# Order of the side work behind the last batch, and three steps of the first pairs, in a kernel of attention and two expert layers

## The edit

It moves steps within the hand-written orders; no step is added, dropped or altered.

- Behind the last batch: the splits of w_in2(3) go from chunks 130 and 131 to 131 and 132, the sums of w_in2(5) from 138 to 139 and its splits from 139 and 140 to 140 and 141. The first two sums of x go from 132 to 136, the last two from 136 to 137, the splits of x's blocks 0 to 3 from 136 and 137 to 137 and 138.
- On SP: the second two blocks of x are loaded at step 129 instead of 128, the x of the last batch is stored at 135 instead of 129, w_in2(5) is loaded at 131 instead of 130 and w_in2(6) at 138 instead of 134.
- On PE, ahead of pair 4: `scores2(3)` and its wait go before the last quarter of chunk 3.
- On ACT, pair 5: `exp2(3)` goes behind `copy_t1(4)`.
- On DVE, pair 7: `at_mix(1)` and `at_low_part(1, 0)` go ahead of three of the pair's four subtractions.

```diff
-MIX_TAIL = {126: 2, 129: 3, 133: 4, 138: 5}
-SPLIT_TAIL = {127: (2, 0), 128: (2, 1), 130: (3, 0), 131: (3, 1), 134: (4, 0), 135: (4, 1), 139: (5, 0), 140: (5, 1)}
-MIX_X_TAIL = {132: (0, 1), 136: (2, 3)}
-X_TAIL = {136: (0, 1), 137: (2, 3), 141: (4, 5), 142: (6,)}
+MIX_TAIL = {126: 2, 129: 3, 133: 4, 139: 5}
+SPLIT_TAIL = {127: (2, 0), 128: (2, 1), 131: (3, 0), 132: (3, 1), 134: (4, 0), 135: (4, 1), 140: (5, 0), 141: (5, 1)}
+MIX_X_TAIL = {136: (0, 1), 137: (2, 3)}
+X_TAIL = {137: (0, 1), 138: (2, 3), 141: (4, 5), 142: (6,)}
...
-                if gc in (126, 128):
-                    for i in ((0, 3), (2, 1))[gc // 2 - 63]:
+                if gc in (126, 129):
+                    for i in ((0, 3), (2, 1))[gc // 3 - 42]:
                         load_x_block(0, i)
-                if gc == 129:
+                if gc == 135:
                     store_x(B - 1)
-                if gc == 130:
+                if gc == 131:
                     sp.wait_ge(low_done, 2 * NPAIRS)
                     for i in range(4):
                         sp.wait_ge(left_out[i], 16 * NPAIRS // 4)
                     load_w_in2(5)
-                if gc == 134:
+                if gc == 138:
                     load_w_in2(6)
...
             second_d(3, 2)
-            second_d(3, 3)
             pe.wait_ge(mb_ready, 2)
             scores2(3)
+            second_d(3, 3)
...
-                if b == 0 and q == 5:
-                    exp2(3)
...
                 if b + 2 < B and q == 5:
                     copy_t1(nxt + 2)
+                    if b == 0:
+                        exp2(3)
                     copy_t1(nxt + 3)
...
                 if b == 0 and q == 7:
                     back2(3)
+                    at_mix(1)
+                    at_low_part(1, 0)
                 for i in range(1, 4):
                     minus_pair(p, i)
...
-                if b == 0 and q == 7:
-                    at_mix(1)
-                    at_low_part(1, 0)
```

## The program it belongs to

```python
def _attn_ref(q, k, v, p):                    # 8 batches, 8 heads, 576 tokens, head size 64, 32 packed rows
    scale = 1.0 / np.sqrt(q.shape[-1])
    def sm_attn(qq, kk, vv):
        s = scale * np.matmul(qq, kk.transpose(0, 1, 3, 2))
        s = s - np.max(s, axis=-1, keepdims=True)
        a = np.exp(s)
        a = a / (np.sum(a, axis=-1, keepdims=True) + 1e-09)
        return np.matmul(a, vv)
    p_packed = sm_attn(p, k, v)
    return sm_attn(q, p_packed, p_packed)

def _moe_ref(x, w_in, w_out):                 # 4608 tokens, 512 wide, 2048 hidden
    h = x @ w_in
    g = h - np.tanh(h)
    return g @ w_out

def _moe2_ref(x, w_in, w_out, s, b):
    h = x @ w_in
    r = np.maximum(h, 0.0)
    g = s * (r * r) + b
    return g @ w_out
```

## The kernel as it stood

| | us |
|---|---|
| median of 3 runs | 1437.34 (1435.67 to 1437.86) |
| the profiled execution | 1435.06 |
| its span | 1433.3 |
| PE busy | 1417.7 (99%) |
| DVE busy | 955.2 (67%) |
| ACT busy | 698.1 (49%) |
| share of PE in the chain that ended last | 94% |
| granted clock of TensorE, mean | 0.999 |

### One profiled run, no edit

The page is one execution under the profiler, slowest core; times in us unless marked ns, Lnnn a source line. Parts: engine busy times, 40 slices in busy tenths (PEclk is TensorE's granted clock), DMA queues, the critical chain, the costliest instruction groups (busy, mean ns, idle before and its releaser), DMA issues.

```text
span 1433.3 us, 23055 instructions
## 1 busy us (share of the span) xinstructions
PE 1417.7 (99%) x8414; PEld 1159.0 (81%) x8414; DVE 955.2 (67%) x1718; ACT 698.1 (49%) x1366; POOL 43.1 (3%) x38
## 2 busy tenths in 40 slices
PE   8999999999999999999999999999999999999999
PEld 6777878787878878887898888888888888888887
DVE  7787878787878778776567554845567455754553
ACT  4776666667666665754334122722246223632243
POOL 1130000000000000000000000000000000000000
PEclk9999999999999999999999999999999999999999
DMA  9888778787876756579697554765556644756135
GB/s 343 283 292 270 254 261 266 238 278 241 275 255 224 258 189 224 186 268 329 226 342 287 202 199 166 280 240 194 206 214 243 253 163 176 279 218 244 59 132 191
DMA packets 130815, 338.63 MB, mean 236 GB/s; under 512 B 26000, under 2 KB 47632, under 8 KB 126096
## 3 DMA queue, kind: packets, MB, share of 16 engines
q1 hardware_dynamic: 130560, 337.09, 66.9%
q10 hardware_dynamic: 144, 0.07, 0.0%
HBM read 282.59 MB, written 54.53 MB: 235 GB/s over the span
## 4 chain that ended last, share of the span: by engine, by line
PE 94%; DMA 2%; DVE 2%; ACT 1%; issue 0%; SPq 0%; ACTq 0%; DVEq 0%
PE banks L307 27%; PE banks L308 26%; PE banks L309 26%; PE banks L842 4%; PE banks L844 4%; PE banks L843 4%; PE banks L673 2%; DMA w_in_ring<-w_in 1%; PE banks L632 1%; PE banks L654 1%; DMA w_out_ring<-w_out_parts_scratch 1%; PE banks L688 1%; DMA x_operands_raw<-x1T_scratch 0%; PE banks L640 0%; DMA x_operands_wide_raw<-x1T_scratch 0%
## 5 line engine op out<-in xcount | busy, mean ns | idle before, releaser
L307 PE MATMUL banks<-g_high,w_out_ring 128*128 128x512 f32 x1152 | 459.3, 399 | 4.4 <-DMA w_out_ring<-w_out_parts_scratch 3.5
L308 PE MATMUL banks<-g_low,w_out_ring 128*128 128x512 f32 x1152 | 451.9, 392 | 0.0
L309 PE MATMUL banks<-g_high,w_out_ring 128*128 128x512 f32 x1152 | 449.6, 390 | 0.0
L307 PEld LDWEIGHTS banks<-g_high,w_out_ring 128*128 128x128 f32 x1152 | 216.5, 188 | 73.8 <-issue 35.5
L1305 ACT ACTIVATE g<-g,small 128x512 f32<-128x512 f32 x144 | 117.4, 815 | 295.8 <-DVE g L1796 295.1
L309 PEld LDWEIGHTS banks<-g_high,w_out_ring 128*128 128x128 f32 x1152 | 216.8, 188 | 47.9
L308 PEld LDWEIGHTS banks<-g_low,w_out_ring 128*128 128x128 f32 x1152 | 216.9, 188 | 34.9
L309 PE MATMUL banks<-x_operands_wide,w_in_first 128*128 128x512 f32 x448 | 174.3, 389 | 0.0
L307 PE MATMUL banks<-x_operands_wide,w_in_first 128*128 128x512 f32 x448 | 174.3, 389 | 0.0
L308 PE MATMUL banks<-x_operands_wide,w_in_first 128*128 128x512 f32 x448 | 174.3, 389 | 0.0
L1800 DVE TENSOR_TENSOR g_low<-g,g_high 128x512 fp32r<-128x512 f32 x144 | 98.9, 688 | 48.8 <-ACT g_high L1309 48.8
(11 more groups left out here) (190 smaller groups left out, 2073.4 us busy)
## 6 DMA issues: line engine op xcount, KB each, us to landing
w_out_ring<-w_out_parts_scratch SPq DMA_DIRECT2D x272, 512.0 KB, 4.1
w_in_first<-w_in_operands_scratch SPq DMA_DIRECT2D x28, 1792.0 KB, 7.3
w_in_ring<-w_in SPq DMA_DIRECT2D x32, 1024.0 KB, 7.3
kT<-k_T SPq DMA_DIRECT2D x16, 576.0 KB, 5.9
qT<-q_T SPq DMA_DIRECT2D x16, 576.0 KB, 8.3
x1T_scratch<-out_store SPq DMA_DIRECT2D x9, 1024.0 KB, 5.6
v_rows<-v_rows SPq DMA_DIRECT2D x8, 1024.0 KB, 6.5
w_out_parts_scratch<-w_out_ring SPq DMA_DIRECT2D x16, 512.0 KB, 5.3
```

The source lines that it names most:

```text
L307: nc.tensor.matmul(out, high, rhigh, start=first, stop=False)
L308: nc.tensor.matmul(out, high, rlow, start=False, stop=False)
L309: return nc.tensor.matmul(out, low, rhigh, start=False, stop=last)
```

## Measured

The edit hardly moved the run time (-0.46%).

| | before | after |
|---|---|---|
| median, us | 1437.34 | 1430.12 (1430.00 to 1431.03, 5 runs) |
| the profiled execution | 1435.06 | 1430.01 |
| its span | 1433.3 | 1428.2 |
| PE busy | 1417.7 | 1417.1 |
| granted clock, mean | 0.999 | 1.000 |

The ratio is 0.9954 with the interval 0.9939 to 0.9968: faster by 0.46%. The forecast was 1430.2. The median agrees with it, but the two profiled executions differ by only 5.05 us where the sum said 7.18.

A forecast was written before the change was run, and what follows sets the result against it. PE bounds the kernel (busy 99% of the span), so only its stops or slow stretches can be won. 5.34 + 0.69 + 0.45 + 0.70 = 7.18 us takes the median from 1437.34 to 1430.2; range 1428.0 to 1433.8.

The forecast's parts named there:

- pair 4: First pairs: PE's stop for move_p1(4) on ACT goes, as scores2(3) comes three matmuls earlier: -0.69 us.
- pair 5: First pairs: PE's stop for copy_t1(4), which stands behind exp2(3) on ACT, goes: -0.45 us.
- pair 8: First pairs: PE's stop for at_low_part(1, 0) on DVE, behind pair 7's subtractions, goes: -0.70 us.
- chunk 134: Second product behind the last batch: PE's stop for late weights, standing and lower clock, goes: -5.34 us.
- chunk 140: Behind the last batch: weights queued behind the moved store land 1.2 us before PE needs them; cost 0.
- signs that the prediction had named as wrong: First matmul of chunk 138 or 140 DMA-released, tail clock under 0.9, or ACT/DVE line before pairs 4, 5, 8.
- SP's times: Behind the last batch: weights of chunk 134 asked for at 651.6, landing at 657.2 to 658.9, ahead of 659.6.
- a small stop: Rival: contention in the store's queue stops PE about 1.5 us at chunk 140, giving 1431.7; chance 0.11.
- The rule on the rate: HBM-to-SBUF limit of about 358 GB/s: four transfers before chunk 140 take 7.3 us, margin about 0.4 us.
- The rule on the order of completion: Completion is not in issue order; if chunk 140's weights overtook the store, the rival of a small stop falls away.
- each stop is taken over by what comes next: Rival: the first-pair edits bring nothing, the next ACT or DVE step taking over each stop: 1432.0, chance 0.10.
- The two halves: Edits behind the last batch, 5.34 us, and in the first pairs, 1.84 us, added to 7.18 us.

The follow-up runs named there:

- experiment 3: Kernel before with only the sums and splits of x moved later, store of x still at 129: median 1433.25 us, ratio 0.9978.
- experiment 4: Kernel before with only the last batch's store of x moved from step 129 to 135: median 1433.96 us, ratio 0.998.
- experiment 1: Kernel before with all the edits behind the last batch and none in the first pairs: median 1431.70 us, ratio 0.996.
- experiment 6: Changed kernel with at_mix(1) and at_low_part(1, 0) put back behind pair 7's subtractions: median 1430.00 us, ratio 0.9956.
- experiment 7: Changed kernel with exp2(3) put back ahead of copy_t1(4) on ACT: median 1430.22 us, ratio 0.9953.
- experiment 12: Changed kernel run and profiled once more, unaltered: median 1430.14 us, ratio 0.9953.
- experiment 5: Changed kernel with the last batch's store of x moved from step 135 to 141: median 1428.58 us, ratio 0.9943.
- experiment 9: Changed kernel with the store of x at 141 and at_high_part(1, 2) behind move_p1 of pair 8: median 1428.65 us, ratio 0.9945.
- experiment 2: Kernel before with only the first-pair edits on PE, ACT and DVE: median 1436.25 us, ratio 0.9998.
- experiment 8: Changed kernel with store at 141, at_high_part(1, 2) behind move_p1(8), and pair 5's cast high_w_out1(8) behind copy_t1(4): median 1428.51 us, ratio 0.9943.
- experiment 11: Changed kernel with the second two blocks of x loaded at step 132 instead of 129: median 1435.60 us, ratio 0.9994.
- experiment 10: Changed kernel with store at 141, at_high_part(1, 2) behind move_p1 of pair 8, and high_w_out1(8) behind tanh_pair(5, 2): median 1427.84 us, ratio 0.9939.

## Looking back

### Why the prediction was right, and where it was not

| step of the sum | forecast | trace after | trace again |
|---|---|---|---|
| ahead of pair 4 | 0 | 0.0 | 0.3 |
| pair 4 | 0.69 | 0.71 | 0.68 |
| pair 5 | 0.45 | -0.13 | 0.56 |
| pair 8 | 0.70 | 0.34 | 0.35 |
| chunk 134 | 5.34 | 5.41 | 4.9 |
| chunk 140 | 0 | -0.9 to -1.0 | -0.7 to -0.8 |
| layer 2 | 0 | -0.3 | -0.1 |
| whole span | 7.18 | 5.05 | 5.86 |

(Both traces against the one of the kernel before.)

The forecast was met in the median, and in part by luck: the sum was 2.1 us too large in the trace, and the last point below says what made up for it. Of the signs that the prediction had named as wrong, two came: the first matmul of chunk 140 is released by a DMA, and an ACT line stands in front of PE in pair 8.

- **The stop of chunk 134** went as the sum had it, 5.41 against 5.34, the low clock included. Experiments 3 and 4 bear out both causes that were read out of the earlier trace rows, the hold on DVE and the 1 MB store in front of the weights: without the hold the stop falls from 3.50 to 2.12, and without the store it goes, but comes back at 140 with 2.29. That is why both edits were needed, which the forecast assumed and did not argue.
- **SP's times** held: left block at 649.41 and weights at 650.76, where the forecast of 651.6 less the 0.9 won before gives 650.7. The weights landed at 657.11, inside the forecast. The blocks of x covered their sums.
- **Chunk 140** is the term that was mis-sized. I called it the narrowest place, with 1.2 us to spare, and put 0 in the sum and 0.11 on a small stop. It came, at 0.89, and not by chance: all five traces with the new tables and the store at 135 have it, between 0.3 and 1.1 (experiments 1, 6, 7, 12 and the first). The landing took 8.7 us where I had summed 7.0; the DMA moved 190 GB/s for three microseconds of that time, and my service times came from a stretch that moved 409. Behind the weights of 139 the left block landed after 2.86 us in the first trace and 3.02 in the second, where I had 1.3. A sum of service times at the best rate is the lower end of a landing. Experiment 5 shows that without the store the weights are in time all the same.
- **The rule on the rate** from the Trainium skill (DMA: Bandwidth & Descriptors, Where 436 GB/s comes from; some 358 GB/s for a core) is not what the traces show in the busy stretches, 402 to 414 GB/s, as I had said. My estimate by it put the weights of 140 at about 675.5; less the 0.8 us by which PE was ahead that is 674.7, and they landed at 675.7. The estimate is 1 us short, my own sum 1.8. By the rows neither rate is the reason: the rate was above 400 with a hole in it.
- **The rule on the order of completion** from the Trainium skill (DMA: Bandwidth & Descriptors, Queues, rings and completion order), that completion is not in order of issue, left it open whether the weights overtake the store. They did not: store and weights issued 0.8 us apart landed at 674.6 and 675.7, in that order. Elsewhere the traces do show it: in experiment 3 a 256 KB piece of w_in2, issued 1.35 us behind the weights of 134, landed at 661.30 and they at 662.61. In the trace of the changed kernel 4 of the 585 transfers were overtaken by more than 0.1 us by one issued behind them.
- **Pair 8**: the step that failed is the reading of what is next late. I named `place_packed` on ACT, with 0.4 to spare, and took PE's need for `move_p1(8)` to be further on. PE waits for it straight behind the first quarter of `second_d`, and ACT has 1.49 us of casts before it. The rival "each stop is taken over by what comes next" was half true. Experiment 6 gives the edit 0.5, experiment 9 0.8 once one of the casts stands behind `move_p1(8)`.
- **Pair 5**: the step that failed is "PE's total work up to there is the same", taken as if the move ahead of pair 4 had no price. It ends chunk 3 1.2 us later, and SP's loads wait for that end. The block that ACT casts in pair 5 took 4.4 to 6.0 us from issue to landing in the four traces with PE's old order (before, experiments 1, 3, 4) and 7.6 to 9.3 in the ten with the new one. PE was ready 0.7 earlier for the gain of pair 4, and ACT, held by this block, was not: the copy did start at 74.16, as forecast, and that was too late. In the second trace the block landed at 70.07, just in time, and 0.56 was won. So the edit of pair 4 can take back the gain of pair 5, by the spread of a landing. Of the three edits only that of pair 4 lies before this block is cast, so the fourteen traces show its effect on the landing; no experiment took it out alone.
- **The two halves are not independent.** I added 1.84 and 5.34. In experiment 2 some 0.1 us of the first is left while the stop of 134 stands, for the reasons given there. With the stop gone they add up, as far as medians with such a spread can show it: part 1 alone is 4.7 (experiment 1), both parts are 7.2 (the first result) and 6.1 (experiment 12).
- **The lower bound of the range** does not come out of its own words. All terms at their upper bound and 1.1 us of spread give 1437.34 - 7.24 - 1.1 = 1429.0, not 1428.0.
- **Why the median was met** although the trace gave 5.05. The profiled execution of before lies 2.3 below its median, that of after 0.1 below. Later runs of the kernel before have 1436.40, 1437.14 and 1436.26 (48 runs, 1434.44 to 1438.71); the changed kernel's 10 runs lie between 1429.28 and 1431.03. By standard deviation that is 0.97 us against 0.44. I carried the 2.3 over in full, as if the offset were the same in every kernel, and that hid the 2.1 by which the sum was too large in the trace. This is the luck in the number. In the session of experiment 12 the medians are 6.1 apart, a little less than the sum. What makes the spread is open. The stop of 134 alone is not it: experiment 8, without that stop, has five runs between 1426.59 and 1431.01.

### What to carry to other kernels

A stall behind a busy transfer queue has a late issue and bytes in front of it; look for both, since either alone wins a part and can move the stall to a later transfer. Time won ahead of a long wait for a transfer can be lost there, by standing and by the low clock behind it. A step moved ahead of another delays that other one: ask which transfers wait for its end. Read the exact place of a wait in the program before naming what is next late, and where a landing leaves 1 us to spare in a queue whose like landings range from 5 to 11 us, put a part of the stop into the sum.

### What the runs showed of the hardware

- The same length of standing still did not always cost the clock. Behind 2.29 us of idle (experiment 4) the granted clock fell to 0.57, and 7 matmuls came 0.43 us apart; behind 2.12 (experiment 3) it stayed 1.00, and behind 3.27 (experiment 11) it stayed 1.00 too. Behind 3.50 and 4.11 (experiment 2) it fell. Executions of one kernel differ as well: the mean clock of experiment 3 was 1.000 in five runs of 1431.65 to 1433.85 and 0.998 in two of 1434.87 and 1436.55, and in experiment 11 it was 0.998 or 0.999 in nine of ten. How long PE stands still does not decide it alone in these rows; what else does was not tried.
- A 512 KB load took 4.3 us from issue to landing with little in front of it, 5.0 in experiment 4 without the store, 8.7 behind the store and a left block, and 11.2 in experiment 3. One and the same load, the weights of 134 in the changed kernel, took 6.35 in one execution and 8.14 in another.
- The DMA rate fell to between 102 and 213 GB/s for a microsecond or two between 666 and 670 in seven traces of the new order (experiments 1, 5, 6, 7, 10, 12 and the first), with the store at 135 and at 141. It is not peculiar to the new order: the kernel before moved 45 and 98 GB/s in the two microseconds from 655. In both places single packets of 4 KB were slow: up to 2.2 us each between 667 and 668 in the changed kernel and up to 1.5 near 656 in the kernel before, where the usual one takes 0.16. Why they are slow is open.
- The same DVE sum of 576 columns took 0.75 us in the kernel before and 1.19 in the changed one. The rows fit POOL as the reason, by who began first. POOL's timeline and then DVE's, first in the changed kernel and then in the kernel before:

```profile
91.24 1.29 POOL L606 TENSOR_TENSOR w_out_ring<-w_out_raw,w_out_ring 128x512 fp32r<-128x512 f32 x1 [6.19 <-ACT w_out_ring L1046]
...
91.96 1.19 DVE L1531 TENSOR_TENSOR probs2T_raw_odd<-probs2T_raw_odd 128x576 f32<-128x576 f32 x1
```
```profile
94.79 1.72 POOL L606 TENSOR_TENSOR w_out_ring<-w_out_raw,w_out_ring 128x512 fp32r<-128x512 f32 x1 [1.80 <-ACT w_out_ring L1046]
...
95.39 1.43 DVE L1534 TENSOR_TENSOR probs2T_raw_odd<-probs2T_raw_odd 128x288 f32<-128x288 f32 x1
```

The slow sum began while POOL was at work (91.24 to 92.53). The fast one began at 94.61, before POOL did at 94.79, and POOL then took 1.72 instead of 1.29. The sum of 288 columns that follows began while POOL was at work and took 1.43, where the same one in the changed kernel, with POOL idle, took 0.46. No experiment tried it alone.
